# A new order of the first two iterations of a fused attention and two-MoE kernel, with products of a zeroed tile in TensorE's waits

## The diff under test

Iterations -1 and 0 are written out for each engine in place of the two calls of `iteration`, in another order. Tile 0's keys and queries are loaded in two halves and split by pairs of heads. ScalarE scales and casts w_out in one instruction, VectorE scales and subtracts in one, GpSimd does one of the four low parts, and `scale_out` goes; w_out has four staging buffers in place of two. GpSimd does one of the four casts of w_in. W' is computed with w_out's transpose as the stationary operand, so that it comes out in the layout in which it is used, and `take_wprime` and `flip_wprime` go. TensorE does 19 products of a zeroed tile (`spin`), into HB, before tile 0's first scores and between its steps; nothing reads them.

```diff
+        def split(a, p=HP - 1):
+            return a + HP if a > 0 else p + 1
+        def keys_split(a, p=HP - 1):
+            return p + 1 if a == 0 else HP + min(p, 1) + 1 if a == 1 else HP + 1 + a
...
-            load_kq(0, 0)
+            def load_first(i):
+                heads = slice(i * H // 2, (i + 1) * H // 2)
+                sp.dma_start(kraw[0][:, heads, :],
+                             kT[0:1, :, :].rearrange("a d (h c) -> (a d) h c", h=H)[:, heads, :]).then_inc(first_in[i], 16)
+                sp.dma_start(qraw[0][:, heads, :],
+                             qT[0:1, :, :].rearrange("a d (h c) -> (a d) h c", h=H)[:, heads, :]).then_inc(first_in[i], 16)
+            load_first(0)
+            load_first(1)
+            load_kq(1, 1)
             load_v(0, 0)
             for c in range(DC):
                 sp.dma_start(wst[c][:, :], w_in[P * c:P * c + P, :]).then_inc(wst_in[c], 16)
             load_vs(0, True)
-            load_kq(1, 1)
...
-            def load_out(k):
-                if k >= 2:
-                    sp.wait_ge(wo_low, k - 1)
-                sp.dma_start(wso[k % 2][:, :].rearrange("p (j n) -> p j n", j=2),
-                             w_out[2 * P * k:2 * P * k + 2 * P, :].rearrange("(j p) n -> p j n", p=P)).then_inc(wo_in[k % 2], 16)
-            load_out(0)
-            load_out(1)
             for c in range(DC):
                 dst = parked[:, 4 * c:4 * c + 4, SPARE:SPARE + F // 4]
                 sp.dma_start(dst, w_outT[P * c:P * c + P, :].rearrange("p (r n) -> p r n", r=4)).then_inc(wot_in, 16)
             load_v(1, 1)
             load_kq(2, 0)
+            for k in range(FC // 2):
+                sp.dma_start(wso[k][:, :].rearrange("p (j n) -> p j n", j=2),
+                             w_out[2 * P * k:2 * P * k + 2 * P, :].rearrange("(j p) n -> p j n", p=P)).then_inc(wo_in[k], 16)
             load_kq(3, 1)
-            load_out(2)
-            load_out(3)
             load_v(2, 0)
             load_k(4, 0)
...
@@ -514,36 +526,32 @@
             def out_low(k):
-                pool.wait_ge(wo_high, k + 1)
-                pool.tensor_tensor(WOL[:, 2 * k:2 * k + 2, 0:DM], wso[k % 2][:, :].rearrange("p (j n) -> p j n", j=2),
-                                   WOH[:, 2 * k:2 * k + 2, 0:DM], ALU.subtract).then_inc(wo_low, 1)
+                pool.wait_ge(wo_high, 2 * k + 2)
+                for j in range(2):
+                    half_ = slice(j * DM, j * DM + DM)
+                    pool.tensor_scalar(wso[k][:, half_], wso[k][:, half_], gcol[:, 2 * k + j:2 * k + j + 1], 1.0,
+                                       ALU.mult, ALU.mult).then_inc(w_scaled, 1)
+                pool.wait_ge(w_scaled, 2)
+                pool.tensor_tensor(WOL[:, 2 * k:2 * k + 2, 0:DM], wso[k][:, :].rearrange("p (j n) -> p j n", j=2),
+                                   WOH[:, 2 * k:2 * k + 2, 0:DM], ALU.subtract).then_inc(wo_low, 2)
+            def in_high(c):
+                pool.wait_ge(wst_in[c], 16)
+                pool.tensor_copy(WIH[:, c, :], wst[c][:, :]).then_inc(w_last, 1)
...
             pool.wait_ge(dve_const, 1)
             make_mask(0)
+            split_low(0, 0, 0, slice(0, 2))
+            split_low(0, 0, 0, slice(2, 4))
+            split_low(0, 0, 0, slice(4, 6))
+            normalise(0, 0)
+            split_low(0, 0, 0, slice(6, 8))
+            normalise(0, 1)
             make_mask(1)
-            split_low(0, 0, 0)
+            normalise(0, 2)
+            split_low(1, 1, 1, slice(0, 2))
+            normalise(0, 3)
+            copy_sinks(0)
+            split_low(1, 1, 1, slice(2, H))
+            in_high(3)
+            normalise(1, 0)
             make_mask(2)
             make_below()
-            iteration(-1, 1, 1, True, False, False)
+            v_differ(1, 1)
+            normalise(1, 1)
+            split_low(2, 0, 2)
+            normalise(1, 2)
+            normalise(1, 3)
+            copy_sinks(1)
             make_routing()
-            iteration(0, 0, 2, True, True, False)
+            norm_solu(0)
...
+            def split_first_high(p):
+                act.wait_ge(first_in[p // 2], 32)
+                heads = slice(2 * p, 2 * p + 2)
+                act.copy(KH[:, heads, 0:STEP], kraw[0][:, heads, :]).then_inc(k_high, 1)
+                act.copy(qs[0][:, heads, :], qraw[0][:, heads, :]).then_inc(q_high, 1)
...
             def out_high(k):
-                act.wait_ge(w_scaled, 2 * k + 2)
-                act.copy(WOH[:, 2 * k:2 * k + 2, 0:DM], wso[k % 2][:, :].rearrange("p (j n) -> p j n", j=2)).then_inc(wo_high, 1)
+                act.wait_ge(wo_in[k], 16)
+                if k == 0:
+                    act.wait_ge(small_in, 32)
+                for j in range(2):
+                    f = 2 * k + j
+                    act.activation(WOH[:, f, 0:DM], wso[k][:, j * DM:j * DM + DM], ACT.Copy,
...
+            split_first_high(0)
+            act.wait_ge(dve_const, 5)
+            split_first_high(1)
+            split_first_high(2)
+            exps(0, 0)
+            split_first_high(3)
+            exps(0, 1)
+            split_k_high(1, 1, 1)
+            exps(0, 2)
+            move_pt(0, 0)
+            exps(0, 3)
+            split_q_high(1, 1)
+            sink_high(0)
+            in_high(0)
+            move_pt(0, 1)
+            move_sinks(0)
+            in_high(1)
+            in_high(2)
+            exps(1, 0)
+            move_x(0)
+            split_k_high(2, 0, 2)
+            exps(1, 1)
+            exps(1, 2)
+            out_high(0)
+            move_pt(1, 0)
+            exps(1, 3)
+            out_high(1)
+            solu_exp(0)
+            split_q_high(2, 0)
+            out_high(2)
+            move_pt(1, 1)
+            move_sinks(1)
+            out_high(3)
+            move_lT(0, 0)
+            move_x(1)
+            move_lT(0, 1)
...
-            def scale_out(k):
-                dve.wait_ge(wo_in[k % 2], 16 * (k // 2 + 1))
+            def out_low(k):
+                dve.wait_ge(wo_high, 2 * k + 2)
                 for j in range(2):
                     f = 2 * k + j
-                    dve.tensor_scalar(wso[k % 2][:, j * DM:j * DM + DM], wso[k % 2][:, j * DM:j * DM + DM],
-                                      gcol[:, f:f + 1], None, ALU.mult).then_inc(w_scaled, 1)
-            def take_wprime():
+                    dve.scalar_tensor_tensor(WOL[:, f, 0:DM], wso[k][:, j * DM:j * DM + DM], gcol[:, f:f + 1],
+                                             WOH[:, f, 0:DM], ALU.mult, ALU.subtract).then_inc(wo_low, 1)
+            def split_wprime():
                 dve.wait_ge(w_prime, 1)
-                dve.wait_ge(pool_const, POOL_CONSTS)
-                for n in range(2):
-                    dve.tensor_copy(padrow[32 * n:32 * n + E, 0:DM], XB[0:E, n, :]).then_inc(wp_step, 1)
...
+            dve.memset(xTh[:, :].bitcast(F32), 0.0).then_inc(dve_const, 1)
             dve.memset(vs[:, :].bitcast(F32), 0.0).then_inc(dve_const, 1)
             dve.memset(esum[:, :, :], 1e-9).then_inc(dve_const, 1)
             dve.memset(lnst[:, 22:23], 1e-9).then_inc(dve_const, 1)
-            split_q_low(0, 0)
+            split_first_low(0)
+            split_first_low(1)
+            dve.wait_ge(pool_const, masks_made(0))
+            mask_scores(0, 0, 0)
+            split_first_low(2)
+            invert(0, 0)
+            mask_scores(0, 1, 0)
+            split_first_low(3)
+            invert(0, 1)
+            mask_scores(0, 2, 0)
+            invert(0, 2)
+            mask_scores(0, 3, 0)
+            invert(0, 3)
+            dve.wait_ge(sink_copied, SINK_STEPS)
+            split_q_low(1, 1)
+            sink_low(0)
+            in_low(0)
+            in_low(1)
             dve.wait_ge(pool_const, masks_made(1))
-            iteration(-1, 1, 1, True, False, False, False)
-            dve.wait_ge(pool_const, masks_made(NMASK - 1))
-            dve.wait_ge(small_in, 32)
-            iteration(0, 0, 2, True, True, False, False)
+            mask_scores(1, 0, 1)
+            in_low(2)
+            invert(1, 0)
+            in_low(3)
+            x_low(0)
+            mask_scores(1, 1, 1)
+            invert(1, 1)
+            mask_scores(1, 2, 1)
+            half_max(0, 0)
+            invert(1, 2)
+            mask_scores(1, 3, 1)
+            out_low(0)
+            half_max(0, 1)
+            solu_max(0)
+            invert(1, 3)
+            keep_prev(1, 0)
+            solu(0, False)
+            out_low(1)
+            keep_prev(1, 1)
+            split_q_low(2, 0)
+            out_low(3)
+            lT_lower(0, 0)
+            x_low(1)
             dve.wait_ge(pool_const, POOL_CONSTS)
...
-            def wprime(r):
-                if r == 0:
+            def wprime(first, end):
+                if first == 0:
                     pe.wait_ge(small_in, 32)
                     pe.wait_ge(wot_in, 16 * DC)
-                for c in range(DC):
```

(157 more changed lines are left out.)

29 lines of the change are left out of this document (2 added, 27 removed).

## The program it belongs to

```python
# q, k, v: [4, 8, 768, 64], float32; n_sink = 4, window = 128
scores = q @ k.T / sqrt(64), kept where key < 4 or 0 <= query - key < 128
x  = softmax(scores) @ v              # heads merged: x is [3072, 512]
h  = x @ w_in                         # w_in [512, 1024]
u  = h * softmax(h)
x2 = (layernorm(u) * g_ln) @ w_out    # w_out [1024, 512]
e  = argmax(x2 @ w_gate, 1)           # 8 experts
out[token] = softmax(x2 @ w_gate)[e] * (relu(x2 @ w1[e]) @ w2[e])
```

## The kernel as it stood

| what | before |
|---|---|
| median of 3 runs | 879.85 us |
| profiled execution: its own time, and its span | 881.34 us, 879.7 us |
| TensorE busy over the span | 817.4 us (93%) |
| busy in 0 to 54.9 us: TensorE, VectorE, ScalarE, GpSimd | 32.68, 33.63, 29.10, 41.14 us |
| busy in 54.9 to 76.5 us: the same | 20.60, 15.08, 11.24, 15.83 us |
| TensorE busy in 80 to 100 us | 19.84 us |
| granted TensorE clock, as a share of full, in 50:52, 52:54, 54:56, 56:58, 58:60, 60:62 us | 1.00, 0.75, 0.50, 0.50, 0.54, 1.00 |
| TensorE busy in the same six | 0.97, 0.00, 1.09, 2.00, 2.00, 2.00 us |

### One profiled run, no edit

How to read it: one execution, slowest core, us unless ns; L and a number is a source line. 1 busy time by engine, 2 the same in 40 slices (tenths; PEclk the granted TensorE clock), 3 DMA queues, 4 the chain that set the end, 5 groups by cost and what they waited for, 6 DMA issues and landing times.

```text
span 879.7 us, 16851 instructions
## 1 busy us (share of the span) xinstructions
PE 817.4 (93%) x5093; PEld 689.0 (78%) x5094; DVE 490.0 (56%) x1590; ACT 439.2 (50%) x1015; POOL 439.5 (50%) x599
## 2 busy tenths in 40 slices
PE   3879999999999999999997389999999999999995
PEld 2558988889888898888986268888788888787884
DVE  4768877888778887788867532322412412345120
ACT  5636656666566665666545052432533533456221
POOL 6876786877868778687763321040040300317100
PEclk9989999999999999999998689999999999999998
DMA  9432223322233222331005393251341711633110
GB/s 330 162 109 62 73 75 106 122 74 74 74 107 122 75 73 73 107 123 49 25 26 217 120 355 110 70 194 36 103 165 39 233 37 50 218 124 128 51 36 21
DMA packets 38252, 95.59 MB, mean 109 GB/s; under 512 B 4909, under 2 KB 6957, under 8 KB 38192
## 3 DMA queue, kind: packets, MB, share of 16 engines
q1 hardware_dynamic: 29856, 74.62, 25.6%
q0 software_dynamic: 4160, 12.61, 3.7%
q10 hardware_dynamic: 4176, 7.63, 3.1%
HBM read 80.14 MB, written 15.76 MB: 109 GB/s over the span
## 4 chain that ended last, share of the span: by engine, by line
PE 79%; DVE 6%; ACT 5%; issue 4%; POOL 3%; DMA 2%; SPq 1%; ACTq 1%; POOLq 0%; DVEq 0%
PE XB L1355 15%; PE HB L1476 15%; PE HB L1329 14%; PE bank L1498 12%; PE bank L1502 6%; PE bank L1271 3%; PE bank L1486 3%; PE bank L1293 2%; PE bank L1295 2%; PE bank L1259 2%; PE bank L1260 2%; PE HB L1370 2%; DMA est<-w 2%; DVE LTl L966 2%; ACT LTh L690 1%
## 5 line engine op out<-in xcount | busy, mean ns | idle before, releaser
L597 POOL DMA_INDIRECT out<-yr,ids x28 | 28.3, 1011 | 225.0 <-issue 225.0
L640 ACT ACTIVATE prob<-prob,nmax 128x260 f32<-128x260 f32 (+1 forms) x192 | 93.4, 489 | 66.1 <-DVE nmax L887 66.1
L1230 DVE TENSOR_TENSOR hTl<-bank,hTh 128x512 fp32r<-128x512 f32 x56 | 38.1, 689 | 153.7 <-ACT hTh L851 150.7
L574 POOL TENSOR_TENSOR WL<-est,WH 128x1024 fp32r<-128x1024 f32 x24 | 58.5, 2462 | 72.8 <-ACT WH L720 72.7
L476 POOL TENSOR_SCALAR prob<-prob,rinv 128x132 f32<-128x132 f32 x192 | 71.4, 384 | 36.5 <-DVE rinv L904 28.7
L472 POOL TENSOR_TENSOR prob<-prob 128x256 f32<-128x256 f32 x80 | 58.8, 735 | 52.0 <-ACT prob L640 51.6
L1060 DVE TENSOR_TENSOR WL<-est,WH 128x1024 fp32r<-128x1024 f32 x40 | 50.7, 1295 | 51.1 <-ACT WH L720 50.9
L846 ACT ACTIVATE hbuf<-HB 128x512 f32<-128x512 f32 x56 | 33.4, 596 | 85.1 <-PE HB L1476 85.1
L887 DVE CUSTOM_DVE_ANT_0 prob<-bank,mask 128x260 f32<-128x260 f32 (+1 forms) x192 | 70.1, 401 | 7.6 <-PE bank L1260 4.7
L720 ACT CAST WH<-est 128x1024 fp32r<-128x1024 f32 x64 | 63.4, 1046 | 21.7 <-issue 12.7
L864 ACT ACTIVATE yr<-bank,gates 128x512 f32 x28 | 19.3, 688 | 103.1 <-PE bank L1502 103.1
(11 more groups left out here) (167 smaller groups left out, 2073.8 us busy)
## 6 DMA issues: line engine op xcount, KB each, us to landing
est<-w SPq DMA_DIRECT2D x64, 512.0 KB, 4.9
kraw<-kT SPq DMA_DIRECT2D x24, 528.0 KB, 3.6
qraw<-qT SPq DMA_DIRECT2D x24, 512.0 KB, 4.7
xs<-routed ACTq DMA_DIRECT2D x29, 257.0 KB, 2.7
vt<-v SPq DMA_DIRECT2D x24, 256.0 KB, 2.6
routed<-padrow SPq DMA_DIRECT2D x8, 257.0 KB, 3.6
wst<-w_in SPq DMA_DIRECT2D x4, 512.0 KB, 7.2
wso<-w_out SPq DMA_DIRECT2D x4, 512.0 KB, 6.7
```

What stands on the lines that cost most here:

```text
L640: act.activation(prob[:, h, scored(a)], prob[:, h, scored(a)], ACT.Exp, bias=nmax[:, h:h + 1], scale=-1.0, accum_out=esum[:, h, 0:1]).then ...
```

## On the chip

New time over old: 0.9952, so close to no change.

The new kernel takes 874.81 us (median of 5 runs, 874.03 to 876.74) against 879.85 us: a ratio of 0.9952, 95% interval 0.9932 to 0.9971. Run again later, it took 0.9959 (0.9942 to 0.9976) of the kernel before. So it is faster, by about 4 us (5.0 between the medians of the first runs, 3.7 between those of the later ones) and not by the 11 forecast. The profiled execution has a span of 872.2 us.

The account below looks back on a forecast made before the run. It took a chain across the engines, with weight preparation in it, to bound the front: iteration 1 near 43 us, 12 us earlier, against 1 to 2 us for GpSimd's low part, net 11 us, so 868.8 us, range 865 to 873.

Parts of the forecast that it names:

- the 11 forecast: Whole kernel: net gain of 11 us, to 868.8 us; faster by over 0.2% given 0.96.
- the front of the kernel is bound by a chain of engines: Before iteration 1 (54.91 us): no engine's work bounds the kernel, a chain across engines with weight preparation in it does.
- what comes off there stays off: Behind 80 us TensorE is nearly full (19.84 us of 20), so time saved ahead of iteration 1 should come off the end.
- the zeroed products bring little: Tile 0: zero products bring nothing much, as it waits for other engines and the clock's dip comes at 54 to 60 us.
- GpSimd's normalisation of tile 0 end near 41 us: Ahead of iteration 1: ends near 41 us in place of 48.3, no low part of w_out ahead, one w_in cast added.
- about 4 us of the earlier first scores reach tile 0's end: Tile 0: first scores start at 5.5 us in place of 9.09, and about 4 us of that reach its end.
- 2 to 3 us from the normalisation to iteration 1: Normalisation of tile 0 to iteration 1's first product: 2 to 3 us in place of 6.6, without 2.88 of scaling.
- the dip of the clock shrink by 1 to 2 us: At 54 to 60 us: 1 to 2 us of the dip to 0.50 may go if TensorE idles less ahead of iteration 1.
- GpSimd's own low part behind the normalisation cost 1 to 2 us: Ahead of iteration 1's work on GpSimd: its low part, about 4.5 us, can cost 1 to 2 us there.

## Looking back

### Why the prediction was right in its direction and wrong in its size

The main cause of the gain of about 4 us: the preparation of w_out (scaling, casts, low parts) no longer stands around tile 0's normalisation, above all not between it and iteration 1. In the kernel before, 6.6 us lay between the end of GpSimd's normalisation (48.3 us) and iteration 1's first product (54.91), with 2.88 us of scaling on VectorE, ScalarE's cast of the result behind it, and 3.94 us in which TensorE waited. With the preparation of w_out moved alone, in the old order of everything else, they shrank to 3.5 us, iteration 2 began at 75.33 us in place of 78.51, and the kernel took 0.9965 of its time (0.9951 to 0.9979). The whole change begins iteration 2 at 74.49 us and takes 0.9952 to 0.9959. So this part alone gives 3.2 us in the profile where the whole gives 4.0; the times, whose intervals overlap, don't resolve the rest. The shares don't simply add up: in the new kernel the normalisation ends 2.2 us earlier (46.13) and the stretch behind it is only 1.2 us shorter (5.4), since TensorE's own work now stands where the scaling stood. What the part is worth inside the new kernel was not measured.

Right: that the front of the kernel is bound by a chain of engines and that what comes off there stays off. The 4.0 us won by iteration 2 are 4.3 at 458 us. Right as far as the times tell: that the zeroed products bring little. Without them iteration 0's first product came at 25.14 us in place of 24.96; the kernel took 0.9976 of the time before (0.9958 to 0.9994), which overlaps with the new kernel's intervals and leaves up to 2 us open.

Wrong, the largest first (the second is a part of the first):

- The prediction had GpSimd's normalisation of tile 0 end near 41 us instead of 48.3, as none of GpSimd's 10.1 us of low parts of w_out stands ahead of it any more. It ended at 46.13 (43.65 + 2.48). Only two of the four low parts, 4.75 us (2.39 + 2.36), had stood ahead of it; the others began at 48.83 and 53.63 us. And the step took GpSimd's work for the bound, though VectorE's statistics, which the normalisation needs, were ready only 1.5 us before GpSimd took them up (43.83 and 45.29), so no more than that was to be had. With all 10.1 us taken from GpSimd and nothing else reordered, the statistics ended at 44.46 us, GpSimd took them up at 44.53, and the normalisation still ended at 48.93 us. In the new kernel those statistics ended at 42.1, because iteration 0's first product began at 24.96 and VectorE has 1.44 us of w_out ahead of the hidden layer's maximum.
- It had about 4 us of the earlier first scores reach tile 0's end. The scores came 2.7 us earlier (6.42 for 9.09), iteration 0's first product 0.65 us (24.96 for 25.61). VectorE does, in fixed order, 2.87 us of tile 1's queries, 1.41 of the sinks and 2.36 of w_in ahead of tile 1's first masks, and ScalarE holds tile 0's result behind their exponentials. Loading the sinks' values early gave nothing (25.17). Putting the masks and the copy of tile 0's result first as well gave 23.59, but iteration 1 then began later, at 53.45 us.
- It had 2 to 3 us from the normalisation to iteration 1. They were 5.4 (46.13 to 51.51). I left TensorE out of this term. Its clock is at 0.50 from 39.4 to 46.2 and from 49.7 to 56.5 us, so its groups of tile 1's values take 0.69 us each in place of 0.44 and end late; tile 0 is turned only at 47.48; and the last products of W' (16 records, 2.26 us) and tile 2's scores stand ahead of iteration 1's first product, though its operand was ready at 49.46 (48.77 + 0.69). With W' computed as before (256 columns to a product, w_gate stationary) in the new order, the stretch took 3.1 us (47.47 to 50.53).
- It had the dip of the clock shrink by 1 to 2 us, as TensorE idles less. With the preparation of w_out moved alone that came true: TensorE waited 1.47 us in place of 3.94 and the clock stayed at 1.00. In the whole change TensorE idles less and the clock falls more. In the kernel before the recorded clock is low once, from 53 to 60 us, behind a wait of 3.94 us of which 2 had passed. The new kernel falls at 39 us, behind a wait of 1.16 us, and again at 50 us, with no wait at all. With W' in its old form, the rest unchanged, it stayed at 1.00 through both places, behind a wait of 1.80 us at the first, although TensorE was busy 1.21 us of 39 to 42 us in place of 2.76. In five profiled executions with the new form the clock fell between 36 and 40 us, in three with the old form (one in the new order, two in the old) it never did. So the new form of W' brings the first of these falls. The second is less sure: it came in three of the five, in a fourth the clock was still down, and in the fifth (without the zero products) it didn't come, and iteration 2 began 3.0 us earlier, at 71.50. With the old form in the new order there is one execution, without it.
- It had GpSimd's own low part behind the normalisation cost 1 to 2 us. It was hidden: the first wait for GpSimd in iteration 1 is 0.50 us, as before (0.51).

The Trainium skill, page "TensorE: Matmul & The Clock Gate", section "HAM oscillation — how this bites in real kernels", has the clock fall when TensorE waits, there for transfers, between bursts of products. By that rule less waiting keeps it up. The kernel before (the fall at 53 us) and the one with w_out moved alone (less waiting, no fall) agree; the new kernel's fall at 49.7 us, with TensorE busy in every microsecond from 45 to 50, is against it, and the measurement decides.

What stays open: how much of the missing 7 us (11 forecast, 4.0 at iteration 2) is clock and how much order. The execution with the clock up from 45.5 us on suggests some 3 us for the second fall, but it also lacks the zero products and is one of ten whose times don't show the gain. W' in its old form began iteration 2 1.5 us earlier than the new kernel, but its time, 0.9957 (0.9937 to 0.9976), is no better, as executions of one program differ by 4 to 8 us.

### What to carry to other kernels

Taking work off an engine gives only as much as passes until that engine waits for another. Follow the operand it will wait for, and price only the pieces that stand in that chain: here 2.88 us of scaling behind the normalisation, and of the 10.1 us of low parts at most 1.5, since half of them did not stand ahead of it and VectorE's statistics came soon after. Count TensorE's own queue in the chain as well: filler in its waits becomes a delay when the thing waited for arrives, and the 8-column products used as filler here were followed by a fall of the clock, at 37 to 39 us, each time. Compare stations (the start of iteration 2) and not only spans, since another stage of the same program moved by 3.8 us between two executions.

### What the runs showed of the hardware

- A busy TensorE is no assurance of its clock. The new kernel's 8-column products with 128-column stationary loads kept it busy (3.00 us of 3 in 48 to 51 us) and the clock still went to 0.50 at 49.7 us.
- A granted clock shown as 1.00 at the start of the kernel is not the rate of the products there: score products of 132 columns came 0.21 us apart at 9 to 15 us in the kernel before, with the granted clock shown as 1.00, and 0.11 us apart behind the zeroed products, also at 1.00.
- VectorE and GpSimd slow each other. VectorE's subtraction of tile 1's queries took 2.87 us beside GpSimd's low part of the keys and its cast of w_in, where its median is 1.22. GpSimd's normalisation took 1.98 us for its two halves before, 2.48 in the new kernel and 2.85 with w_out moved alone, where VectorE makes low parts beside it. The Trainium skill, page "SBUF — State Buffer", section "🔬 SBUF: two separate sides", says that the two engines share a port pair as an exclusive lock, also for a VectorE instruction with two inputs in SBUF beside a GpSimd instruction that reads SBUF; these VectorE instructions have two such inputs, and the trace agrees. The low parts of w_out moved to VectorE thus gave back 0.9 us, with w_out moved alone, on the normalisation they were to make room for.
